# Masking four heads in one VectorE operation, with beta times the causal mask built on GpSimd

### What is the reference?

```python
for t in range(S):
    kt, vt, bt = (k_n[:, :, t], v[:, :, t], beta[:, :, t, None])
    y[:, :, t] = np.einsum('bhd,bhde->bhe', q[:, :, t], state)
    v_old = np.einsum('bhde,bhd->bhe', state, kt)
    state = state + bt[:, :, :, None] * np.einsum('bhd,bhe->bhde', kt, vt - v_old)
...
h = x @ w_in
g = h * (1.0 / (1.0 + np.exp(-h)))
x = g @ w_out
...
for e in range(E):
    out += P[:, e:e + 1] * (np.maximum(x @ w1[e], 0.0) @ w2[e])
```

### Which lines change?

GpSimd multiplies the causal mask by beta of all eight heads of a unit, once for A and once for P, into one buffer `masks`, 1,024 columns of float32. VectorE masks a bank with one operation of 512 columns that reads that buffer, in place of four operations of 128 columns with beta as a scalar per row. The buffer is shared: the build for P waits until A of that period is masked, and the build for A until P of the period before is masked. The first build stands among the constants that GpSimd makes at the start; the others stand in slots 1 and 4. VectorE's early waits for the constants now ask for one step less, since the causal mask no longer counts as one.

```diff
+            masks = ab("masks", [128, 2, NP, C], F32)
...
+        MASKS = {}
+        for n in range(-1, NU + 1):
+            for which, u in ((0, unit(n + 1)), (1, unit(n - 1))):
+                if u:
+                    MASKS[which, u.n] = len(MASKS) + 1
...
+            def build_masks(u, which, period):
+
+                if which == 0:
+                    if period >= 2:
+                        pool.wait_ge(s_pm, 2 * (period - 1))
+                    elif period >= 0:
+                        pool.wait_ge(s_am, 2 * (period + 1))
+                else:
+                    pool.wait_ge(s_am, 2 * min(period + 2, NU))
+                nc.gpsimd.tensor_tensor(
+                    masks[:, :, :, :],
+                    causal[:, 0, :].unsqueeze(1).unsqueeze(1).to_broadcast([128, 2, NP, C]),
+                    beta_t[:, u.c, u.b * H:(u.b + 1) * H].rearrange("p (j o) -> p o j", o=2).unsqueeze(3)
+                    .to_broadcast([128, 2, NP, C]), ALU.mult).then_inc(s_masks, 1)
...
             const(nc.gpsimd.tensor_copy(blocks[:, 0, :], ident16[:, :]))
+            pool.wait_ge(s_beta_ok, 1)
+            build_masks(unit(0), 0, -1)
             for r in HALVES:
                 const(nc.gpsimd.tensor_copy(ident_h[r, :], ident16[r, r]))
...
+                    if x and s == 1:
+                        build_masks(x, 0, n)
+                    if l and s == 4:
+                        build_masks(l, 1, n)
                     mlp(part, s)
...
             def mask(u, odd, dst, which, done):
-                for j in range(NP):
-                    h = 2 * j + odd
-                    ins = nc.vector.scalar_tensor_tensor(
-                        out=dst[:, h, :], in0=pC[odd][:, C * j:C * (j + 1)],
-                        scalar=beta_t[:, u.c, u.b * H + h:u.b * H + h + 1], in1=causal[:, which, :],
-                        op0=ALU.mult, op1=ALU.mult)
-                ins.then_inc(done, 1)
+                dve.wait_ge(s_masks, MASKS[which, u.n])
+                nc.vector.scalar_tensor_tensor(
+                    out=dst[:].rearrange("p (j o) t -> p o j t", o=2)[:, odd],
+                    in0=pC[odd][:, :].rearrange("p (j t) -> p j t", j=NP),
+                    scalar=(1.0, SA)[which], in1=masks[:, odd], op0=ALU.mult, op1=ALU.mult).then_inc(done, 1)
```

More of the change, by code:

```diff
@@ L216, in deltanet_moe @@
         s_gram_p = sem("gram_p")
+        s_masks = sem("masks")
         s_am = sem("am")
@@ L891, in _ @@
             const(nc.gpsimd.tensor_scalar(causal[:, 1, :], causal[:, 1, :], 1.0 / SA, None, ALU.mult))
-            pool.sem_inc(s_consts, 1)
             def block_masks(levels):
@@ L1009, in _ @@
             for n in range(PERIODS):
-                x, d, part = unit(n + 1), unit(n - 2), part_of(n)
+                x, l, d, part = unit(n + 1), unit(n - 1), unit(n - 2), part_of(n)
                 for s in range(SLOTS):
@@ L1435, in masked @@
                 if u.n == 0 and lev == FIRST_LEVELS:
-                    dve.wait_ge(s_consts, 4)
+                    dve.wait_ge(s_consts, 3)
                 dve.wait_ge(s_p_done[u.p], 7 * u.k + lev + 1)
@@ L1536, in _ @@
             low_k(first)
-            dve.wait_ge(s_consts, 2)
             mask_a(first, 0)
             mask_a(first, 1)
-            dve.wait_ge(s_consts, 3)
+            dve.wait_ge(s_consts, 2)
             diagonal_blocks(first)
```

### What did one profiled run look like?

One profiled execution on the slowest core, in us unless ns is written; L12 is line 12 of the kernel. 1 busy time (PEld: TensorE's weight loads), 2 busy tenths in 40 slices (PEclk: granted clock), 3 DMA queues, 4 the chain that ended last, 5 costly groups with the idle time before them and its releaser, 6 DMA issues.

```text
span 2176.7 us, 58693 instructions
## 1 busy us (share of the span) xinstructions
PE 2111.4 (97%) x25270; PEld 1600.7 (74%) x25270; DVE 1585.1 (73%) x3323; ACT 1004.5 (46%) x1894; POOL 702.6 (32%) x639
## 2 busy tenths in 40 slices
PE   4799999999999999999999999999999999999999
PEld 3688888888888776677776667777666777666776
DVE  7987787878775367777777777777777777777666
ACT  4666666666665444333344433334433334443333
POOL 5144434444422423243322321332332232232112
PEclk9899999999999999999999999999999999999999
DMA  4211111111000200000000000000000000000000
GB/s 126 61 25 21 24 21 24 24 25 25 17 17 2 88 2 30 1 30 30 1 30 30 1 30 30 1 1 30 30 1 30 30 1 30 30 1 1 30 30 30
DMA packets 92834, 54.21 MB, mean 25 GB/s; under 512 B 75776, under 2 KB 89088, under 8 KB 92192
## 3 DMA queue, kind: packets, MB, share of 16 engines
q1 hardware_dynamic: 88672, 43.95, 7.3%
q10 hardware_dynamic: 3904, 6.50, 0.9%
HBM read 45.72 MB, written 4.72 MB: 23 GB/s over the span
## 4 chain that ended last, share of the span: by engine, by line
PE 83%; DVE 7%; POOL 4%; ACT 3%; issue 3%; DVEq 0%; POOLq 0%
PE pC L819 17%; PE pM L809 16%; PE pA L819 9%; PE pM L732 8%; PE pZ L809 8%; PE pP L809 8%; PE pM L718 5%; PE pX L819 4%; PE pP L540 2%; PE pC L512 1%; POOL norm L944 1%; PE pX L563 1%; PE pZ L567 1%; POOL mid L965 1%; DVE a L1390 1%
## 5 line engine op out<-in xcount | busy, mean ns | idle before, releaser
L1039 POOL TENSOR_TENSOR mid<-s,mid 128x1024 f16<-128x1024 f32 x144 | 306.3, 2127 | 972.0 <-ACT mid L1284 972.0
L819 PE MATMUL pC<-wop,mid 128*128 128x192 f16 x4608 | 396.5, 246 | 0.0
L809 PE MATMUL pM<-x,wop 128*128 128x512 f16 x1728 | 388.6, 379 | 0.0
L819 PEld LDWEIGHTS pC<-wop,mid 128*128 128x128 f16 x4608 | 381.8, 98 | 0.0
L809 PEld LDWEIGHTS pM<-x,wop 128*128 128x128 f16 x1728 | 169.0, 98 | 203.6
L1273 ACT ACTIVATE h<-pP 128x512 f32<-128x512 f32 x96 | 57.3, 597 | 500.1 <-PE pP L809 500.1
L1284 ACT ACTIVATE mid<-s 128x1024 f16<-128x1024 f32 x192 | 203.0, 1057 | 141.9 <-DVE s L1689 140.4
L965 POOL TENSOR_TENSOR mid<-g,mid 128x256 f16<-128x256 f32 x192 | 155.1, 812 | 250.1 <-ACT mid L1167 249.2
L718 PE MATMUL pM<-x,mid 128*128 128x256 f16 x1728 | 206.9, 274 | 6.0 <-DVE g L1497 5.9
L819 PE MATMUL pA<-wop,mid 128*128 128x192 f16 x2304 | 205.8, 246 | 2.0 <-DVE mid L1667 2.0
L819 PEld LDWEIGHTS pA<-wop,mid 128*128 128x128 f16 x2304 | 192.0, 98 | 14.4 <-DVE mid L1667 4.0
(11 more groups left out here) (234 smaller groups left out, 3589.2 us busy)
## 6 DMA issues: line engine op xcount, KB each, us to landing
stage<-in_moe_w SPq DMA_DIRECT2D x15, 1536.0 KB, 6.6
x<-in_q SPq DMA_DIRECT2D x24, 192.0 KB, 2.7
v_in<-in_v SPq DMA_DIRECT2D x24, 192.0 KB, 2.7
out<-mid SPq DMA_DIRECT2D x12, 384.0 KB, 2.4
k_in<-in_k SPq DMA_DIRECT2D x23, 192.0 KB, 3.6
x<-in_moe_w_in ACTq DMA_DIRECT2D x1, 3072.0 KB, 11.5
x<-in_moe_w_out ACTq DMA_DIRECT2D x1, 3072.0 KB, 12.9
wop<-in_moe_w SPq DMA_DIRECT2D x1, 1536.0 KB, 10.3
```

Of the source, the lines that this page charges most:

```text
L809: ins = pe.matmul(dst[:, :], a, b, start=kd == 0 and m_ == 0, stop=kd == KD - 1 and m_ == 2)
L819: ins = pe.matmul(bank_[:, i * DH:(i + 1) * DH], a, b, start=start and i == 0 and j == js[0] and m_ == 0, stop=stop and i == 1 and j == js ...
L1039: nc.gpsimd.tensor_tensor(aop[:, 1, S1:, j, :], s32[:, g % 2, :, :], aop[:, 0, S1:, j, :], ALU.subtract).then_inc(s_s_lo, 1)
```

### How long did it take before?

| | |
|---|---|
| time, median of 3 | 2178.77 us (2178.64 to 2179.18) |
| profiled execution | 2178.42 us, span 2176.7 us |
| PE busy | 2111.4 us (97%) |
| DVE busy | 1585.1 us (73%) |
| ACT busy | 1004.5 us (46%) |
| POOL busy | 702.6 us (32%) |
| 0 to 60 us: PE / DVE / ACT / POOL busy | 27.59 / 46.99 / 24.68 / 30.36 us |
| 60 to 140 us, the same | 64.97 / 72.68 / 55.74 / 26.84 us |
| 270 to 327.3 us (two periods), the same | 56.34 / 45.20 / 35.80 / 22.23 us |
| granted TensorE clock, 0 to 60 / 60 to 140 / 140 to 900 us | 1.00 / 0.87 / 1.00 of full speed |

### What happened to the run time?

The edit cost 0.62% of the run time.

The kernel became slower by 13.6 us: 2192.47 us (2191.77 to 2192.61) against 2178.84 us, each the median of four executions, a ratio of 1.0062 with a 95% interval of 1.005 to 1.0074. The profiled execution has a span of 2190.7 us against 2176.7.

The account below looks back on a forecast made before the run. VectorE was taken to bound the first 105 us and TensorE the rest; +4.5 us at the start, -3 up to 105 us and -4 after 140 us gave about -2.5 us: 2176 us, range 2169 to 2182.5.

Parts of the forecast that it names:

- The saving on a mask: VectorE's masking: eight operations of 2.16 us become two of 512 columns at 1.29 us, 0.87 us less per mask.
- The sum over the first stretch: Seven masks between 30 and 105 us, each 0.87 us shorter, save VectorE 6 us.
- The price of a build on GpSimd: Each of 48 GpSimd products of 1,024 columns takes about 2.2 us, judged by 0.83 us for 384 columns.
- the builds fit into GpSimd's pauses: On GpSimd, the builds fit into its pauses; no size given.
- what a build costs VectorE: VectorE is charged 0.4 us per build for operations with both inputs in SBUF, 3 us up to 105 us.
- The gain of 3 to 4 us after 140 us: Shorter masks lead TensorE's 5.7 us wait for q in each layer-1 period; 3 to 4 us come back.
- The collision that was foreseen: After 140 us the second build collides with the diagonal blocks on the chain to q; no separate size given.
- The start: GpSimd is the chain; the first builds and the wait for beta make VectorE's norm bound come 4.5 us later.
- The stretch from 30 to 105 us: On VectorE, 6 us saved by masks less 3 us charged for builds leaves a gain of 3 us.
- The way to a slower kernel that the forecast named: Contention eats the saving; builds push GpSimd's square root 0.4 us ten times; with the start, 2186 us; slower: chance 0.17.

### Why was the prediction wrong?

The forecast was 2176 us, some 2.5 us less than before, with a chance of 0.17 for a slower kernel; the kernel took 2192.47 us, 13.6 us more than before and above the range of 2169 to 2182.5. The lags named below are how much later than in the kernel before VectorE starts the same operation.

**The main cause** is that each build on GpSimd is one instruction of 1.90 us, and that a VectorE operation with both inputs in SBUF that starts beside it stands still until it ends: all 20 subtractions that a build overlapped ended 0.54 to 0.56 us after the build. In each layer-1 period the second subtraction of the low part of P met the build of slot 1 and took 2.09 us (2.20 in the last) in place of 0.68. It stands ahead of the products g that TensorE and the square root on GpSimd wait for, so a pair of periods lost 1.0 us. With the same build one slot earlier, in a pause of GpSimd, the subtraction took 0.68 us and the kernel 2180.15 us; with the build cut into eight instructions in the old place it took 2180.04 us.

- **The saving on a mask was right.** A mask of eight operations and 2.16 us was to become 1.29 us, and did. With the wide masks and a single build (which leaves out beta of all units but the first) the kernel took 2172.49 us, 6.05 less than before. The sum over the first stretch was too high: seven masks were to save 6 us between 30 and 105 us, and that kernel's lag fell by 3.53 us there (3.37 at 30 us to -0.16 at the first product g of period 4).
- **The price of a build on GpSimd was nearly right:** 2.2 us forecast from a smaller product, 1.90 measured. That the builds fit into GpSimd's pauses was right too in the layer-1 periods: after the build GpSimd waited for ScalarE again (0.80 and 1.26 us).
- **The step that failed is what a build costs VectorE:** 0.4 us each in the first stretch, and after 140 us nothing but a collision of the second build with the diagonal blocks. The 0.4 was read from a subtraction of 1.13 us beside GpSimd work, where 0.69 is the rule, and taken for a price that a longer build would not raise. The 1.13 us was a hold: the subtraction ended 0.55 us after a GpSimd operation of 1.21 us that had started before it. Holds last as long as the other engine's instruction has still to run: beside builds of 1.90 us, up to 1.74 us (2.42 less 0.68), and 1.41 us in each layer-1 period. So the hold should have been sized by the length of the new instruction, and placed by looking at which VectorE operations stand where the build starts.
- **The gain of 3 to 4 us after 140 us had the wrong sign for the same reason.** The collision that was foreseen, of the second build with the diagonal blocks, came and was small: 1.45 us in a layer-1 period where it was 1.27 before. The costly one was of the first build with the subtractions, a place that the forecast held to be free since GpSimd is free there. From unit 4 to unit 20 the lag grew by 8.06 us, from 7.83 to 15.89. With no build after the first, a pair of periods gained 0.60 us, so the shorter masks do win time there.
- **The start was forecast well, at 4.5 us;** the norm bound, for which VectorE waits on GpSimd, came 4.26 us later. But the lag was 5.55 us by the first unit's residual, as two more holds fell in between: scaling the keys took 2.65 us in place of 0.96 (at 40.11 us), and a product of the diagonal blocks with a mask 1.75 in place of 0.42 (at 64.29). With the first two A masks in the old form and without their builds the kernel took 2188.97 us, so 3.5 us of the loss are the start's.
- **The stretch from 30 to 105 us, forecast to win 3 us, lost 1.2:** the lag was 4.26 us at the norm bound and 5.47 at the first product g of period 4. Beside the two holds just named, a weight operation of 1.22 us took 2.32 at 86.83 us. With one build alone the same stretch won 3.53 us, so the other builds cost 4.7 us there, where 3 were charged.
- **The way to a slower kernel that the forecast named** had the right wait, the square root that VectorE needs in each layer-1 period, but a wrong reason and too small a price: builds in GpSimd's queue were to push it by 0.4 us. It came 1.43 us later in its period, pushed by the held subtraction. With the build in eight pieces, which keep GpSimd at work for 3.44 us in place of 1.90, it came only 0.43 us later than before, and the kernel was 12.4 us faster than the change. The 2186 us of that way do not add up either: 4.5 us at the start and ten times 0.4 make 2187.3.

What stays open: how the cost in the first 105 us divides among its holds, and why 2.35 us come back in the last periods.

### What carries over to other kernels?

Moving work from VectorE to GpSimd is not paid in GpSimd's idle time alone: look up which VectorE operations take both inputs from SBUF and may start while the new instruction runs, and charge each the rest of that instruction, not a share of it. If such an operation is on the path, start the GpSimd instruction where VectorE reads PSUM, or cut it into short ones; here either gave back 12 of 13.6 us, with GpSimd working as long or longer. A hold that precedes a wait for another engine costs little: with the build moved one slot, the layer-2 periods kept a subtraction of 2.42 us, and what the builds still cost came to some 0.2 us a pair of periods. So ask of each collision what its engine waits for next.

### What did the runs show of the hardware?

- Cutting a GpSimd product of 1,024 columns into eight of 128 raised its time from 1.90 to 3.18 us (eight times the median of 0.398), so an instruction more costs about 0.18 us (1.28 / 7), an estimate that takes the price of a column for the same in both forms. The longest single piece took 1.38 us: it started at 87.19 us, 0.12 us after a VectorE operation of 1.24 us with two inputs in SBUF, and so a short piece seems to be held in its turn; this rests on the trace alone.

```profile
L956 POOL TENSOR_TENSOR masks<-causal,beta_t x384: 390/398/1381, 8.7 to 692.1; 128x128 f32<-128x128 f32 x192
```

- The hold also met a tiny VectorE operation with a single tensor input: one of 8 columns (an operation with constants, SBUF to SBUF) that started 0.06 us after the first build took 1.87 us, where its like took 0.15 before the change. VectorE operations with an input in PSUM went through builds unchanged: the 21 products g that a build overlapped took 0.42 to 0.43 us each, as without one.
